# Delta-rule attention and two MLPs: chain products reordered into one bank, a fourth bank for the triangular inverse, the power as its own step, two levels unmasked

**Trace summary.** How to read it: one execution, slowest core, us unless ns; L and a number is a source line. 1 busy time by engine, 2 the same in 40 slices (tenths; PEclk the granted TensorE clock), 3 DMA queues, 4 the chain that set the end, 5 groups by cost and what they waited for, 6 DMA issues and landing times.

```text
span 1261.1 us, 36656 instructions
## 1 busy us (share of the span) xinstructions
PE 1163.3 (92%) x15975; PEld 1024.6 (81%) x15975; DVE 678.3 (54%) x1170; ACT 588.8 (47%) x1145; POOL 520.4 (41%) x340
## 2 busy tenths in 40 slices
PE   3677999999999999999999999999999999999998
PEld 1345888888888888888888888998888888888886
DVE  5988866666666766666766676445312121212111
ACT  4445555555555555555555555546332332333222
POOL 2756666666666666666666666200000000000000
PEclk9769999999999999999999999999999999999999
DMA  3230001111111111111111100034010101010000
GB/s 124 88 95 20 21 23 28 28 27 28 27 28 28 27 28 28 27 28 27 28 28 27 28 15 15 9 121 151 1 50 1 50 1 51 1 48 4 1 26 25
DMA packets 40334, 44.50 MB, mean 35 GB/s; under 512 B 6000, under 2 KB 34288, under 8 KB 39792
## 3 DMA queue, kind: packets, MB, share of 16 engines
q1 hardware_dynamic: 40176, 42.15, 11.1%
HBM read 32.70 MB, written 9.44 MB: 33 GB/s over the span
## 4 chain that ended last, share of the span: by engine, by line
PE 65%; POOL 14%; DVE 7%; issue 7%; ACT 5%; DMA 1%; SPq 0%; ACTq 0%; DVEq 0%; POOLq 0%
PE bank L1239 16%; PE bank L1254 16%; POOL Noff L627 12%; PE bank L1201 11%; PE bank L1214 8%; PE bank L1086 4%; ACT NA_hi L676 2%; PE bank L1101 2%; DVE NA_lo L897 2%; PE bank L1115 2%; POOL kc_lo L638 1%; PE bank L1117 1%; ACT Tt L704 1%; PE bank L1141 1%; PE bank L1073 1%
## 5 line engine op out<-in xcount | busy, mean ns | idle before, releaser
L627 POOL TENSOR_TENSOR Noff<-NA_hi,const 128x1024 f16<-128x1024 f16 (+1 forms) x192 | 369.2, 1929 | 274.5 <-ACT NA_hi L676 178.0
L1029 DVE TENSOR_TENSOR g_lo<-gg,g_hi 128x512 fp32r<-128x512 f32 x96 | 66.4, 692 | 277.4 <-ACT gg L822 277.2
L819 ACT ACTIVATE g_hi<-bank 128x512 fp32r<-128x512 f32 x96 | 57.5, 599 | 255.4 <-PE bank L1239 255.4
L1201 PE MATMUL bank<-xT_hi,wg_hi 128*128 128x128 f16 x864 | 158.9, 220 | 1.5 <-DVE xT_lo L959 1.5
L1201 PE MATMUL bank<-xT_hi,wv_hi 128*128 128x128 f16 x864 | 157.9, 219 | 1.2 <-DVE hid_lo L976 1.2
L1214 PE MATMUL bank<-hid_hi,wo_hi 128*128 128x128 f16 x864 | 157.3, 219 | 1.6 <-DVE hid_lo L976 1.6
L1201 PE MATMUL bank<-xT_lo,wg_hi 128*128 128x128 f16 x864 | 158.4, 219 | 0.0
L1201 PE MATMUL bank<-xT_hi,wg_lo 128*128 128x128 f16 x864 | 158.4, 219 | 0.0
L1201 PE MATMUL bank<-xT_lo,wv_hi 128*128 128x128 f16 x864 | 157.6, 219 | 0.0
L1201 PE MATMUL bank<-xT_hi,wv_lo 128*128 128x128 f16 x864 | 157.6, 219 | 0.0
L1214 PE MATMUL bank<-hid_lo,wo_hi 128*128 128x128 f16 x864 | 157.1, 219 | 0.0
(11 more groups left out here) (147 smaller groups left out, 3250.9 us busy)
## 6 DMA issues: line engine op xcount, KB each, us to landing
stage<-w_out SPq DMA_DIRECT2D x7, 768.0 KB, 4.8
k_raw<-k_tok SPq DMA_DIRECT2D x24, 192.0 KB, 2.3
q_raw<-q_col SPq DMA_DIRECT2D x48, 96.0 KB, 2.5
v_raw<-v_tok SPq DMA_DIRECT2D x24, 192.0 KB, 2.8
x_col<-x2T SPq DMA_DIRECT2D x24, 192.0 KB, 2.0
xt_lo<-x_col SPq DMA_DIRECT2D x6, 768.0 KB, 4.3
out_col<-ot SPq DMA_DIRECT2D x6, 768.0 KB, 3.5
stage<-w_in SPq DMA_DIRECT2D x3, 1024.0 KB, 5.2
```

The costliest lines, as they stand in the source:

```text
L627: nc.gpsimd.tensor_tensor(Noff[:, u.par, level % 2, hs, :], NA_hi[:, u.tri, hs, 0, :], mask, ALU.mult).then_inc(s_pm, 1)
L819: nc.scalar.activation(g_hi[:, x.f % 4, :], HB[x.f % 4][:, :], ACT.Mish).then_inc(s_ghi, 1)
L1029: nc.vector.tensor_tensor(g_lo[:, x.f % 4, :], gg[:, x.f % 2, :], g_hi[:, x.f % 4, :].bitcast(F32), ALU.subtract).then_inc(s_glo, 1)
L1201: mm = nc.tensor.matmul(out[:, m * P:(m + 1) * P], w[:, k, f * P:(f + 1) * P], x[:, u.par, k, :], start=(k == 0 and i == 0), stop=(k == KT ...
```

**Timings so far.**

| what | before |
| --- | --- |
| time, median of 3 runs | 1264.03 us (1264.02 to 1264.32) |
| profiled execution, its own time | 1262.94 us |
| its span | 1261.1 us |
| busy: PE, PEld, DVE, ACT, POOL | 92%, 81%, 54%, 47%, 41% |
| PE busy from 400 to 700 us | 281.32 of 300 us, granted clock 1.00 |
| chain that ended last, by engine | PE 65%, POOL 14%, DVE 7%, issue 7%, ACT 5% |
| distance of the same instruction in two neighbouring slots | 32.57 us |
| chain's products KS, 12 matmuls of 96 columns (KU has the same shape) | 0.51 us |

**Task.**

```python
for t in range(S):
    y[:, :, t] = einsum('bhd,bhde->bhe', q[:, :, t], state)
    v_old = einsum('bhde,bhd->bhe', state, k_n[:, :, t])
    state = state + beta_t * einsum('bhd,bhe->bhde', k_n[:, :, t], v_t - v_old)
x = y as [3072, 384]
xn = x / sqrt(mean(x * x) + 1e-6) * rms_g
x2 = (silu(xn @ w_gate) * (xn @ w_val)) @ w_out        # d_ff 1536
h = x2 @ w_in                                          # d_ff 2048
out = (h * tanh(softplus(h))) @ w_out
```

**Change tried.**

- `Y`, the result's products, moves from its own bank `psY` into the chain's bank `psC`, and behind `KU`; `xn`, its transposes and their evictions read `psC` too. The bank set free becomes the inverse's fourth.
- The power becomes a step of its own, `pow`, between `ms` and `xn`; the fractions of chain, norm and `xT` move.
- Levels 6 and 7 use the unmasked matrix `NA_hi`; their `P` evictions move from VectorE to ScalarE, which copies only the blocks that belong to the level. GpSimd masks levels 1 to 5 only.
- `Tt`, the masked level 1 plus the identity, is made by GpSimd in one operation behind masks 1b and 2, no longer by VectorE in two.
- The state's reset is a memset in place of a multiplication by `keep`.

```diff
-CHAIN = ["KS", "U1", "NU", "TR", "Y", "KU"]
-NORM = ["ms", "xn"]
+CHAIN = ["KS", "U1", "NU", "TR", "KU", "Y"]
+NORM = ["ms", "pow", "xn"]
...
-    return step == "KT" or step[0] in "TZ"
+    return step == "KT" or step[0] in "TZ" or step in ("P6", "P7")
...
+MASKED = 5
 MASKS_AFTER = {"GA1": ["1a"], "GA3": ["1b", "2"], "P1b": ["3"]}
-MASKS_AFTER.update({f"P{level - 2}": [f"{level}"] for level in range(4, LEVELS + 1)})
-STREAMS = {"x2": (-1, ["X2"], 0.34, 0.4), "mlp": (0, None, 0.0, 1.0), "chain": (1, CHAIN, 0.0, 0.54),
-           "norm": (1, NORM, 0.46, 0.76), "xT": (1, ["xT"], 0.8, 0.92), "inv": (2, None, 0.0, 1.0), "prep": (4, PREP, 0.1, 0.9)}
+MASKS_AFTER.update({f"P{level - 2}": [f"{level}"] for level in range(4, MASKED + 1)})
+STREAMS = {"x2": (-1, ["X2"], 0.34, 0.4), "mlp": (0, None, 0.0, 1.0), "chain": (1, CHAIN, 0.0, 0.5),
+           "norm": (1, NORM, 0.44, 0.8), "xT": (1, ["xT"], 0.78, 0.88), "inv": (2, None, 0.0, 1.0), "prep": (4, PREP, 0.1, 0.9)}
...
-        X = bank[0:3]
-        psC, psY, psG, psV, psO = bank[3:8]
+        X = bank[0:4]
+        psC, psG, psV, psO = bank[4:8]
...
+                if step == "GA3":
+                    pool.wait_ge(s_pm, pm(u, "1b"))
+                    nc.gpsimd.tensor_tensor(Tt[:, u.par, :, :], Noff[:, u.par, 1, :, :],
+                                            ident16.unsqueeze(1).to_broadcast([P, H, P]), ALU.add).then_inc(s_tt1, 1)
...
             def norm(step, u):
-                if step == "xn":
+                if step == "pow":
...
+                if step[0] == "P":
+                    to, of = columns(Pm[:, level - 2, :, :], level, 0), half_columns(src, level)
+                    if level == LEVELS:
+                        parts = [(slice(P // 2, P), slice(0, 1))]
+                    else:
+                        parts = [(slice(P // 4, P // 2), slice(0, 2)), (slice(3 * P // 4, P), slice(1, 2))]
+                    for rows, blocks in parts:
+                        done = nc.scalar.activation(to[rows, :, blocks, :], of[rows, :, blocks, :], ACT.Copy, scale=1.0 / N_SCALE)
+                    done.then_inc(s_iea, 1)
+                    return
...
-                    nc.vector.tensor_tensor(Tt[:, u.par, hs, :], Noff[:, u.par, 1, hs, :],
-                                            ident16.unsqueeze(1).to_broadcast([P, HH, P]), ALU.add).then_inc(s_tt1, 1)
...
+                            w = Noff[:, u.par, level % 2, h, :] if level <= MASKED else NA_hi[:, u.tri, h, 0, :]
...
                 if step == "KS":
+                        pe.wait_ge(s_xTd, u.count(1, 0))
...
                 elif step == "Y":
-                    pe.wait_ge(s_ca, ca(u, "U_lo"))
-                    if u.back(1).exists():
-                        pe.wait_ge(s_xTd, u.count(1, 0))
+                    pe.wait_ge(s_cd, cd(u, "S"))
...
                 elif step == "KU":
+                    pe.wait_ge(s_ca, ca(u, "U_lo"))
```

More of the change, by code:

```diff
@@ L234, in build @@
         ident = sb(a, "ident", [P, P], F32)
-        keep = sb(a, "keep", [P, UNITS], F32)
         powers = sb(a, "powers", [P, 2, H], F32)
@@ L254, in build @@
         ot = sb(b, "ot", [P, KT, TILE], F32)
-        gap = sb(b, "gap", [P, 2144], F32)
+        gap = sb(b, "gap", [P, 2120], F32)
         w2o_hi = sb(b, "w2o_hi", [P, F2, DM], F32R)
@@ L339, in build @@
         PREP_N = len(PREP)
-        C_D = 6
-        CD = {"Z": 1, "Dif": 2, "Res": 3, "S": 5, "Keep": 6}
+        C_D = 5
+        CD = {"Z": 1, "Dif": 2, "Res": 3, "S": 5}
         C_A = 3
@@ L370, in iea, with pm @@
         def iea(u, step): return INV_AT["act", u.c, step]
-        def pm(u, step): return MASK_AT[u.c, step[1:]]
+        def pm(u, which): return MASK_AT[u.c, which]
         def cmm(u, step): return u.count(len(CHAIN), CHAIN.index(step) + 1)
@@ L573, in _ @@
             last = Unit(UNITS - 1)
-            sp.wait_ge(s_cd, cd(last, "Keep"))
+            sp.wait_ge(s_cd, cd(last, "S"))
             sp.wait_ge(s_xTm, last.count(1, 1))
@@ L617, in masked @@
                     if u.back(2).exists():
-                        pool.wait_ge(s_imm, imm(u.back(2), f"P{LEVELS}"))
+                        pool.wait_ge(s_imm, imm(u.back(2), f"P{MASKED}"))
                 elif level == 2:
                     if u.back(2).exists():
-                        pool.wait_ge(s_imm, imm(u.back(2), f"P{LEVELS - 1}"))
+                        pool.wait_ge(s_imm, imm(u.back(2), f"P{MASKED - 1}"))
                 else:
@@ L624, in masked @@
                     if level == 3:
-                        pool.wait_ge(s_tt1, u.count(HALVES, HALVES))
+                        pool.wait_ge(s_tt1, u.count(1, 1))
                 mask = const16[:, level, :].unsqueeze(1).to_broadcast([P, hs.stop - hs.start, P])
@@ L736, in norm @@
                         act.wait_ge(s_norm, norm_n(u.back(1), "ms"))
-                    nc.scalar.activation(xn[:, :], psY[:, 0:DM], ACT.Square, accum_out=small_m[:, 0:1]).then_inc(s_ysq, 1)
-                else:
+                    nc.scalar.activation(xn[:, :], psC[:, 0:DM], ACT.Square, accum_out=small_m[:, 0:1]).then_inc(s_ysq, 1)
+                elif step == "xn":
                     act.wait_ge(s_rms, u.count(1, 1))
                     act.wait_ge(s_ysq, u.count(1, 1))
-                    nc.scalar.activation(xn[:, :], psY[:, 0:DM], ACT.Copy, scale=small_m[:, 2:3]).then_inc(s_xn, 1)
+                    nc.scalar.activation(xn[:, :], psC[:, 0:DM], ACT.Copy, scale=small_m[:, 2:3]).then_inc(s_xn, 1)
             def xT(step, u):
-                act.wait_ge(s_cd, cd(u, "Keep"))
+                act.wait_ge(s_cd, cd(u, "S"))
                 if u.back(1).exists():
@@ L750, in xT @@
                     act.wait_ge(s_mmm, mmm(u.back(2), "V2"))
-                nc.scalar.copy(xT_hi[:, u.par, :, :], psY[:, 0:DM].rearrange("p (k t) -> p k t", k=KT)).then_inc(s_xTa, 1)
+                nc.scalar.copy(xT_hi[:, u.par, :, :], psC[:, 0:DM].rearrange("p (k t) -> p k t", k=KT)).then_inc(s_xTa, 1)
             def x2_out(step, u):
@@ L804, in _ @@
             for level in range(2, LEVELS + 1):
-                eye = columns(ident16, level, 1)
-                dst = columns(Pm[:, level - 2, :, :], level, 1)
+                eye, dst = ident16, Pm[:, level - 2, :, :]
+                if level <= MASKED:
+                    eye, dst = columns(eye, level, 1), columns(dst, level, 1)
                 nc.scalar.copy(dst, eye.unsqueeze(1).to_broadcast(list(dst.shape))).then_inc(s_eye, 1)
@@ L948, in chain @@
                     blocks = psC[:, 0:DM].rearrange("p (i e) -> p i e", i=PAIRS)
+                    if (u.c + 1) % UPB == 0:
+                        nc.vector.memset(St[:, :, :], 0.0).then_inc(s_cd, 2)
+                        return
                     for j in range(2):
@@ L952, in chain @@
                                                        ALU.mult, ALU.add).then_inc(s_cd, 1)
-                    dve.wait_ge(s_cd, cd(u, "S"))
-                    at = slice(u.c, u.c + 1)
-                    nc.vector.tensor_scalar(St[:, :, :], St[:, :, :], keep[:, at], None, ALU.mult).then_inc(s_cd, 1)
             def xT(step, u):
                 dve.wait_ge(s_xTa, u.count(1, 1))
-                nc.vector.tensor_tensor(xT_lo[:, u.par, :, :], psY[:, 0:DM].rearrange("p (k t) -> p k t", k=KT),
+                nc.vector.tensor_tensor(xT_lo[:, u.par, :, :], psC[:, 0:DM].rearrange("p (k t) -> p k t", k=KT),
                                         xT_hi[:, u.par, :, :], ALU.subtract).then_inc(s_xTd, 1)
@@ L1007, in _ @@
                 nc.vector.memset(x, 0.0).then_inc(s_zero, 1)
-            nc.vector.memset(keep[:, :], 1.0).then_inc(s_zero, 1)
             nc.vector.memset(powers[:, 0, :], 0.5).then_inc(s_zero, 1)
             nc.vector.memset(powers[:, 1, :], -0.5).then_inc(s_zero, 1)
-            dve.wait_ge(s_zero, 10)
-            nc.vector.memset(keep[:, :].rearrange("p (b g) -> p b g", g=UPB)[:, :, UPB - 1:UPB], 0.0).then_inc(s_ready, 1)
+            dve.wait_ge(s_zero, 9)
+            nc.vector.memset(small_m[:, :], 0.0).then_inc(s_ready, 1)
             dve.wait_ge(s_ready, 1)
@@ L1088, in inv @@
                 elif step[0] == "P":
-                    pe.wait_ge(s_pm, pm(u, step))
+                    if level <= MASKED:
+                        pe.wait_ge(s_pm, pm(u, step[1:]))
                     if level == 2:
@@ L1100, in inv @@
                         for h in range(H):
-                            mm = nc.tensor.matmul(dst[:, h * P // 2:(h + 1) * P // 2], Noff[:, u.par, level % 2, h, :],
+                            w = Noff[:, u.par, level % 2, h, :] if level <= MASKED else NA_hi[:, u.tri, h, 0, :]
+                            mm = nc.tensor.matmul(dst[:, h * P // 2:(h + 1) * P // 2], w,
                                                   columns(Tm[:, u.par, h, :], level, 0), start=True, stop=True)
@@ L1105, in inv @@
                     if level == 2:
-                        pe.wait_ge(s_tt1, u.count(HALVES, HALVES))
```

(12 more changed lines are left out.)

**Effect.** Run time went up by 3.8%.

The changed kernel takes 1312.33 us (1310.57 to 1314.16, 4 runs) against 1264.03 us before: a ratio of 1.0383, 95% interval 1.0365 to 1.0401. It is slower by 48.3 us. The profiled execution's span is 1310.3 us, 49.2 us more than before.

A forecast was written before the change was run, and what follows sets the result against it. The prediction took a loop through GpSimd to pace each slot: 15.2 + 12.97 us, xn, transposes at 28.9, then 4.4 us, giving 33.26. Some 20 slots add 14 us, the last return 2 to 3: +11.5, 1275.5 us, range 1244 to 1288.

The forecast's parts named there:

- The loop: Steady slot, through GpSimd's masks and power, ScalarE's xn and TensorE's transposes: paces the slot, 33.26 us, 0.7 more than now.
- GpSimd's stretch: GpSimd's gapless work from third and fourth masks to the power's end: 10.87 us plus 2.1 for the Tt add, 12.97.
- from there to the transposes: From the power's end at 28.2 us, through ScalarE's xn ending at 28.8, to the transposes' start at 28.9.
- from TensorE's slot start to GpSimd's stretch: Slot's start to GpSimd's masks: 15.45 us now, 0.75 off for the lost Z wait, 0.5 added by KU, so 15.2.
- The deleted masks: GpSimd's masks of levels 6 and 7: stand outside its gapless stretch, between idle times of 5.18, 0.64 and 1.96 us.
- The vanishing waits: TensorE's recurring waits for VectorE's Pm and NA_lo and ScalarE's Tt, about 2 us a slot: targeted by the change.
- TensorE's work behind the start of the transposes: TensorE's rest of the slot: 3.9 us today, about 4.4 with the transposes placed earlier.
- The sum: Whole kernel: +14 us over some 20 slots, less 2 to 3 us returned by the last slots, gives +11.5 us.
- 2 to 3 us of gain: The last slots, which have no masks: return 2 to 3 us.

**Why the prediction had the direction and the cause, and not the size.**

The main cause of the measured outcome is the `Tt` add on GpSimd, which stands ahead of the norm's power in GpSimd's order. With `Tt` put back on VectorE and all else changed, the kernel took 1238.39 us against 1312.33 us for the whole change; with `Tt` left on GpSimd and only the power moved, ahead of `kc_lo` and the mask of level 4, it took 1243.52 us in one run. The prediction was 1275.5 us with a range of 1244 to 1288; the 1312.33 us measured lie above it.

- The loop. It was said that a slot is paced by a loop: GpSimd from the masks 1b and 2 (called the third and fourth there) to the power, ScalarE's `xn`, the transposes, the rest of TensorE's slot, and back. For the changed kernel that was right. In the slot whose GpSimd stretch starts at 505.18 us the terms said and measured are: GpSimd's stretch 12.97 and 12.82 us; from there to the transposes 0.7 and 0.66; from TensorE's slot start to GpSimd's stretch 15.2 and 15.12. In the kernel before, the loop ran through GpSimd as well, but its last leg was another: `xn` ended at 528.37 us and the transposes started at 530.12 without a wait, while TensorE had waited for ScalarE's `Tt` eviction, which stands behind `xn` in ScalarE's order:

```profile
528.99 0.40 PE L1101 MATMUL bank<-Tm,Noff 128*128 128x64 f16 x8 [0.76 <-ACT Tt L704]
```

- The deleted masks. It was said that the masks of levels 6 and 7 stand outside this stretch. The trace bears that out: without them GpSimd's busy share falls from 41% to 35%, the stretch starts 15.12 us behind the slot's start where it was 15.45, and GpSimd only stands idle longer in front of it, 4.76 us in place of 1.96. The deletion was not tried by itself.
- The vanishing waits. It was said that the three waits of about 2 us a slot go and are hidden in the end by the longer loop. That was right as well: without the `Tt` move a slot takes 31.45 us, 1.1 us less than before, with waits of at most 0.5 us left. How much of that the fourth bank returns and how much the evictions moved to ScalarE was not tried apart.
- The term that failed is TensorE's work behind the start of the transposes, put at 4.4 us a slot. It was priced at full speed. In the 19 steady slots it took 6.3 us on average. The slot whose clock stayed at 1.00 took 4.9, the others 5.8 to 7.3; the slot that starts its stretch at 505.18 is one of the longest, 7.3 us (518.66 to 525.97), with TensorE's granted clock at 0.50, its lower level of 1.2 GHz, from about 518 to 524.7. So the new wait of 2.15 us does not cost only its own length: the clock falls while TensorE waits, and the work behind runs at half of it. That the clock is the reason, and not a longer loop, is shown from two sides. The one steady slot of the changed kernel whose clock stayed at 1.00, with the same waits, took 33.46 us, where the mean of 19 slots is 34.92. And with 40 matmuls that fill the wait in front of the transposes the clock stayed at 1.00, slots took 33.47 us, and the kernel 1285.47 us, which lies inside the predicted range.
- The sum, then, in the span's 49.2 us. The loop at full clock adds 33.46 - 32.56 = 0.90 us in 19 slots, 17 us (forecast 0.7 us in 20 slots, 14 us). The clock adds 34.92 - 33.46 = 1.46 us in 19 slots, 28 us, of which the forecast had nothing. The rest, 4.5 us, lies outside these slots (5.6 us more behind them, 1.1 us less ahead of them), where the forecast had 2 to 3 us of gain; it was not followed further.
- No row stood behind the full clock. The steady part before has a clock of 1.00 with waits of 0.63, 0.68 and 0.76 us in a slot, and none of 2 us. The start of the same trace held a warning: from 31.5 to 94.6 us, where TensorE waited again and again, several times for 2 us and more, its mean clock was 0.75 and then 0.66 in two slices of the page. The prediction put a wait of some microseconds into each slot and kept the clock.

The Trainium skill, "TensorE: Matmul & The Clock Gate", section "Part 1: The HAM clock gate", says that the array's clock is gated by how busy TensorE has been, with 1.2 GHz when it has been idle and 2.4 GHz when busy. The trace agrees: 0.50 behind the wait, 1.00 with the wait filled. By that rule a forecast of a new recurring wait has to ask for a second term, for slower work behind it; here that term was larger than the first, 28 us against 17 us.

**What to carry to other kernels.**

Work given to an engine with idle time is free only if it does not stand, in that engine's order, ahead of something that others wait for: GpSimd was busy 41% of the span and still had no gap between its masks and the power. When an operation must move there, move the awaited one in front of it; with the `Tt` add kept on GpSimd, that order alone was worth 69 us here (1312.33 against 1243.52, the latter one run). And price a new wait of TensorE twice: its length, and the work behind it if the granted clock falls, which the matmuls per microsecond in the windows show.

**What the runs showed of the hardware.**

Whether a wait of about 2 us brings the clock down depends on more than its length, and on more than the waits around it. In the kernel of before with the `Tt` move alone, 15 of 19 slots had a wait of 2.4 us and kept 1.00, and 4 with the same wait fell to a mean of 0.95. In the whole change 18 of 19 slots fell, to means of 0.90 to 0.95, and one kept 1.00, with the same two waits of 0.62 and 2.15 us in all of them. Without the long wait no steady slot fell: not with it filled by matmuls, not with the power moved ahead. What decides it where the wait stands stays open here.

The wait of 0.6 us, for `hid_lo`, seems to have a cause of its own. In the kernel after, a VectorE operation on 128x8 elements starts just behind the start of a GpSimd mask and ends with it, and `hid_lo` stands behind it in VectorE's order; the timelines of VectorE and GpSimd:

```profile
512.15 2.08 DVE L880 TENSOR_SCALAR small<-small 128x8 f32<-128x8 f32 x1 [1.72 <-POOL small L605]
...
512.09 2.12 POOL L627 TENSOR_TENSOR Noff<-NA_hi,const 128x1024 f16<-128x1024 f16 x1
```

Its median over 24 units is 2.09 us. With `Tt` back on VectorE it starts 0.31 us into a mask, at 407.57, takes 1.84 us and ends with the mask again (409.41 and 409.39). In the kernel before it starts 0.09 us ahead of a mask's end, at 524.21, and its median is 0.16 us. The Trainium skill, "SBUF — State Buffer", section "SBUF: two separate sides", says that VectorE, in some of its operations, and GpSimd share a pair of ports under an exclusive lock that is held for a whole instruction. The trace fits that: 2.08 us beside a mask of 2.12 us. It was seen in the timelines and not tried by itself, and no run here shows whether this operation is one of those.
